# Side work of the tensor engine moved between the two products of a slot

**Profiler page.** One profiled execution on the slowest core, in us unless ns is written; L12 is line 12 of the kernel. 1 busy time (PEld: TensorE's weight loads), 2 busy tenths in 40 slices (PEclk: granted clock), 3 DMA queues, 4 the chain that ended last, 5 costly groups with the idle time before them and its releaser, 6 DMA issues.

```text
span 1427.4 us, 26831 instructions
## 1 busy us (share of the span) xinstructions
PE 1410.2 (99%) x8124; PEld 1219.2 (85%) x8125; DVE 905.1 (63%) x1761; ACT 766.8 (54%) x1574; POOL 393.3 (28%) x345
## 2 busy tenths in 40 slices
PE   7999999999999999999999999999999999999998
PEld 5888888888888888888888988888888888888886
DVE  8996888886688887578888666676323323342221
ACT  6876576766666575657676666563324223242221
POOL 4422343532253433334343323221000000001001
PEclk9999999999999999999999999999999999999999
DMA  9631022121012122002121002035411411501110
GB/s 243 171 75 65 1 73 47 51 51 49 1 48 51 53 46 51 24 1 73 37 61 26 24 1 82 1 104 173 161 46 41 157 44 33 169 29 52 37 42 34
DMA packets 132383, 90.25 MB, mean 63 GB/s; under 512 B 107160, under 2 KB 113048, under 8 KB 132128
## 3 DMA queue, kind: packets, MB, share of 16 engines
q1 hardware_dynamic: 126128, 69.49, 18.3%
q0 software_dynamic: 5840, 18.92, 3.5%
q10 hardware_dynamic: 288, 0.33, 0.1%
HBM read 69.80 MB, written 21.28 MB: 64 GB/s over the span
## 4 chain that ended last, share of the span: by engine, by line
PE 94%; DVE 2%; POOL 1%; ACT 1%; issue 1%; DMA 0%; SPq 0%; POOLq 0%; DVEq 0%; ACTq 0%
PE ps L586 28%; PE ps L587 28%; PE ps L588 28%; PE ps L806 2%; PE ps L680 2%; PE ps L772 1%; PE ps L702 1%; PE ps L686 1%; PE ps L691 1%; PE ps L722 1%; PE ps L672 0%; PE ps L643 0%; DVE wo_lo L1263 0%; DMA q_sb<-q 0%; DVE gs L1115 0%
## 5 line engine op out<-in xcount | busy, mean ns | idle before, releaser
L1553 POOL TENSOR_TENSOR g_lo<-gs,g_hi 128x384 fp32r<-128x384 f32 x191 | 195.0, 1021 | 564.0 <-ACT g_hi L911 563.9
L586 PE MATMUL ps<-x_hi,wi_hi 128*128 128x384 f32 x768 | 277.9, 362 | 0.0
L587 PE MATMUL ps<-x_lo,wi_hi 128*128 128x384 f32 x768 | 260.1, 339 | 0.0
L588 PE MATMUL ps<-x_hi,wi_lo 128*128 128x384 f32 x768 | 260.0, 339 | 0.0
L899 ACT ACTIVATE usq<-ps 128x384 f32<-128x384 f32 x192 | 94.0, 490 | 283.9 <-PE ps L588 283.2
L587 PE MATMUL ps<-wo_lo,g_hi 128*128 128x512 f32 x570 | 226.8, 398 | 0.0
L586 PE MATMUL ps<-wo_hi,g_hi 128*128 128x512 f32 x570 | 225.6, 396 | 0.0
L588 PE MATMUL ps<-wo_hi,g_lo 128*128 128x512 f32 x570 | 225.1, 395 | 0.0
L1112 DVE SCALAR_TENSOR_TENSOR gs<-gs,ps 128x384 f32<-128x384 f32 x192 | 105.9, 551 | 141.3 <-ACT gs L906 140.1
L1363 DVE TENSOR_TENSOR t_lo<-ps,t_hi 128x512 fp32r<-128x512 f32 x37 | 25.6, 691 | 241.8 <-ACT t_hi L1001 241.8
L1115 DVE TENSOR_TENSOR gs<-gs,usq 128x384 f32<-128x384 f32 x192 | 171.4, 893 | 0.0
(11 more groups left out here) (225 smaller groups left out, 2699.7 us busy)
## 6 DMA issues: line engine op xcount, KB each, us to landing
w_raw<-w SPq DMA_DIRECT2D x10, 2048.0 KB, 10.1
xrow<-scratch SPq DMA_DIRECT2D x36, 257.0 KB, 2.6
v_sb<-v SPq DMA_DIRECT2D x60, 144.0 KB, 3.3
k_sb<-k SPq DMA_DIRECT2D x56, 144.0 KB, 3.2
q_sb<-q SPq DMA_DIRECT2D x56, 144.0 KB, 3.0
in_raw<-w_in SPq DMA_DIRECT2D x8, 512.0 KB, 5.6
out_raw<-w_out SPq DMA_DIRECT2D x8, 512.0 KB, 6.3
scratch<-pad_d SPq DMA_DIRECT2D x8, 257.0 KB, 4.3
```

Source lines behind the costliest of these rows:

```text
L586: mm(out_, a_hi, b_hi, start=first, stop=False)
L587: mm(out_, a_hi, b_lo, start=False, stop=False)
L588: return mm(out_, a_lo, b_hi, start=False, stop=last)
L1553: G.tensor_tensor(g_lo[:, (s - 1) % 3], gs[:, (s - 1) % 2], g_hi[:, (s - 1) % 3].bitcast(F32), ALU.subtract).then_inc(glo_ready, 1)
```

**Timings so far.**

| | before |
|---|---|
| measured time, median of 3 (lowest to highest) | 1429.99 us (1429.02 to 1430.61) |
| span of the profiled execution | 1427.4 us |
| TensorE (PE) busy | 1410.2 us, 99% |
| VectorE (DVE) busy | 905.1 us, 63% |
| ScalarE (ACT) busy | 766.8 us, 54% |
| GpSimd (POOL) busy | 393.3 us, 28% |
| chain that ended last | PE 94%, DVE 2%, POOL 1%, ACT 1%, issue 1% |
| waits of PE from 200 to 1000 us | 0.6 us in all, one wait |
| transposes of `kfold` on PE (L660) | 24, from 169.4 to 775.6 us |

**Computes.**

```python
# 1. attention, 8 x 8 heads, 576 rows, 64 wide
q_s = softmax(q, axis=-1);  k_s = softmax(k, axis=2)      # k over the rows
x = q_s @ (k_s.T @ v)                                      # 4608 rows x 512
# 2. a dense layer
h = x @ w_in                                               # 512 -> 2048
y = (h - tanh(h)) @ w_out                                  # 2048 -> 512
# 3. one of 8 experts for each row
logits = norm(y) @ norm(expert_emb).T / tau
e = argmax(logits);  gate = softmax(logits)[e]
out[mask] = gate[mask, None] * (relu(y[mask] @ w1[e]) @ w2[e])   # 512 -> 1024 -> 512
```

**Change tried.** In every slot from chunk 15 on, the call of the second product is moved from ahead of the attention and routing work to behind it. No operation is added or dropped, and the lists of the other engines and all semaphores stay as they are. The first 15 chunks, in the start-up list, are not touched.

```diff
         def slot(m, s):
             if within(m, s, 2):
                 first_product(m + (s + 2) // SUPER, (s + 2) % SUPER)
-            second_product(m, s)
             attention("PE", m, s, part)
             if isinstance(m, int) and m == 0 and s == AHEAD - 1:
                 pe.wait_ge(enT_ready, 1)
                 pe.wait_ge(tri_ready, 1)
             routing(m, s)
+            second_product(m, s)
```

**Effect.** Slower: a run takes 4.3% more time than it did.

| | before | after |
|---|---|---|
| measured time, median (lowest to highest) | 1429.53 us (1429.02 to 1430.61) | 1490.91 us (1489.93 to 1493.12) |
| span of the profiled execution | 1427.4 us | 1488.9 us |
| TensorE busy | 1410.2 us | 1425.6 us |
| VectorE busy | 905.1 us | 904.2 us |

The kernel became 61.4 us slower: the ratio is 1.0427, with a 95% interval of 1.0415 to 1.044. The forecast was 1467 us with a range up to 1482, so the direction was right and the time lies outside the range.

A forecast was written before the change was run, and what follows sets the result against it. The prediction took TensorE to bound the slots, with no idle time to give back. It summed 1430 + 26 (kfold) + 14 (router work) = 1470 us, lowered to 1467 us for overlapping waits, with a range of 1448 to 1482.

The forecast's parts named there:

- The term for kfold: At the transposes of kfold, TensorE waits for VectorE's reduction: 24 pairs of heads at about 1.1 us, some 26 us.
- the term for the router work: At turns, logits and ranks, TensorE waits 1 to 1.9 us for each of 11 blocks routed in slots, some 14 us.
- the third logits beside attention work: In the router work, they would start at 551.2 while their last piece ends at 552.15, a wait of 1 us.
- a first turn beside attention work: In the router work, it would start at 509.9 while its squares end at 510.27, a wait of 0.4 us.
- The discount: Over all side work, some waits overlap, so the summed 1470 us was lowered to 1467 us.
- The way to the other side: In the slots, VectorE and ScalarE get ahead and switching costs less: about 1427 us; chance of faster by over 0.2%: 0.04.

**Why the direction was right and the size too small.**

**The main cause.** The change makes TensorE ask for the inputs of its side work one second product (2.1 us) sooner, while VectorE and ScalarE finish these inputs when they did before. TensorE works in order, so it waits, and the second product, whose inputs are ready, waits behind. Counted from the start of one matmul to the start of the next, the waits are 57.1 us, of 61.4 us that the kernel lost. With attention alone between the products the kernel took 1462.52 us, and with the same order on TensorE and VectorE's reduction to kfold (a first step to the maximum of the keys) made a slot earlier 1442.9 us. With routing alone between them it took 1491.82 us, and with the same order on TensorE and VectorE's last piece of y for the logits made earlier 1470.7 us. The loss follows the inputs.

**The term for kfold was right.** The prediction said that for each of the 24 pairs of heads TensorE's transpose of kfold waits for the reduction on VectorE, up to 1.26 us, 26 us in all. Measured were 25.4 us in the changed kernel, and 25.0 us with attention alone between the products.

**The step that failed is the term for the router work.** The prediction took 1 to 1.9 us for each of the 11 blocks routed in slots, 14 us. The logits, the turns of the rows and the ranks took 21.3 + 3.7 + 2.7 = 27.7 us, the logits alone more than the whole term: 8.6 us in the six blocks with attention work beside them, 1.4 us a block, and 19.1 us in the five without, 3.8 us a block. The first error is that I reckoned from one stretch that holds attention work and took the five blocks without it at the same price. In these TensorE has less to do: its slot is only 4.2 us long, while VectorE ends the last piece 4.8 us after the first product whose chunk it works on. In the slots with logits of these five blocks TensorE waited 0.67 us each, and 1.5 us in three of the fifteen, where a reduction for the next attention work (qmax) stands ahead of the piece on VectorE: 12.7 us. The turns and ranks that waited, five of each, were in these blocks too. The second error is that the third logits beside attention work, forecast at 1 us, cost 1.0 us in three blocks and 1.9 us in the other three (2.11 us from start to start where 0.25 is normal): 8.6 us in all. The 0.4 us that the prediction took for a first turn beside attention work did not come: none of the turns there waited.

**A term was missing.** Of the 24 transposes of kmax (the maximum made from kfold) six waited, at the first pair of heads of each group of four, 0.6 us each and 3.8 us in all. The prediction had nothing for them.

**The discount had no ground.** The prediction took 3 us off the sum since waits would overlap, with no row for it. The two terms that it summed measured 25.4 + 27.7 = 53.1 us with all overlap in them, against 40 forecast. Not all of the loss is such waits. Up to the experts the profiles are 62.5 us apart, and 5.4 of these are no wait: about 1.5 us is a stretch of TensorE at half clock, 1.5 us stood in this pair of profiles before the moved work begins (102.00 against 103.53 us at the transposes of the expert embeddings), and 2.4 us stay open. Among the experts 1.0 us comes back, where the profile before has a stretch at half clock.

**The way to the other side did not happen.** It was that the other engines get ahead, and that the changes between kinds of matmul get cheaper. The other engines' elementwise work starts at the end of a first product, and each wait moves that end later for all of them. VectorE's busy time hardly changed (905.1 us before, 904.2 after), so the longer span gave it idle time alone, and that was no help. With attention alone between the products and the reduction to kfold a slot earlier, 10.5 of the 13.1 us lost are waits; the other 2.6 us are all that is left for the changes.

**Waits hide one another.** Attention alone between the products costs 32.8 us and routing alone 62.0, while both together cost 61.4. A wait for kfold also gives VectorE the time for the piece behind it: 21 of the 33 logits waited with both moved, and all 33 with routing alone. It is the same the other way round. With the transposes of kfold and the logits put back behind the second product, and all other side work left between the two, the kernel took 1461.96 us: 46.7 us of waits went, and 19.1 us came back at kmax, the ranks and the turns.

**What to carry to other kernels.**

On an engine that works in order and is never idle, filler work belongs where its inputs are long done; between two large pieces, put first the one whose inputs are ready. For each small piece read two numbers, when its input ends and when its engine would reach it in the new order, and do so in every kind of stretch: where the bounding engine has least to do the cover is thinnest. A wait that is taken away moves all later arrivals forward, so the gain is less than the wait (here 29 us, for 46.7 us of waits at kfold and the logits), and the sum of single changes is not the change of the sum.

**What the runs showed that was not expected.**

In the kernel with routing alone between the products (1491.82 us) TensorE's clock fell to half in five short stretches inside the slots, each right behind one of the long waits for the logits. One of them, in the timeline (start us, duration us, engine, line, operation) and in the table of windows (us, then busy us of PE, PEld, DVE, ACT, POOL, granted clock, DMA share, GB/s):

```profile
498.74 0.46 PE L722 MATMUL ps<-en,y 128*128 128x24 bf16 x12 [1.99 <-DVE y L1201]
...
499.60 0.39 PE L588 MATMUL ps<-wo_hi,g_lo 128*128 128x512 f32 x1
...
500.50 0.63 PE L588 MATMUL ps<-wo_hi,g_lo 128*128 128x512 f32 x1
500.93 0.63 PE L586 MATMUL ps<-wo_hi,g_hi 128*128 128x512 f32 x1
501.35 0.63 PE L587 MATMUL ps<-wo_lo,g_hi 128*128 128x512 f32 x1
```

```profile
499.00:502.50 3.50, 3.50 (x19) 2.75 (x16) 3.03 (x13) 0.80 (x2) 0.65 (x1) 0.65 0.00 0
```

After an idle time of 1.99 us the second product runs on at first with starts 0.23 us apart, and then 0.43 us apart, at 1.2 GHz in place of 2.4; the low clock lasts until about 503.4. Each stretch is 3.4 us long in the record of the clock. With matmuls that take 0.43 instead of 0.23 us it loses some 1.5 us, five of them 7.6 us, an estimate from these rows; with the 54.9 us of waits that makes 62.5 us, against 62.0 measured. The changed kernel had one such stretch in its slots, at 501.6 us, behind an idle time of 1.64 us. The kernel with routing alone and VectorE's last pieces earlier had one, at 900.6 us, behind 1.56 us. The kernel with attention alone between the products, whose waits for kfold are 1.1 us at most, had none in its slots. The Trainium skill, TensorE: Matmul & The Clock Gate, section "HAM oscillation — how this bites in real kernels", tells of a kernel in which waits between groups of matmuls bring the clock down, so that the next group runs at half clock. These traces agree that waits bring the clock down, but there the waits are some 3 to 5 us long, and here they were shorter: of the nine idle times of 1.7 to 2.0 us in the kernel with routing alone, between stretches of full work, five were followed by a fall. What sets these five apart from the other four stays open.
